# Attention ahead of two layers: q and k loaded in token order, block-shaped score products, and another memory map

### Which function is being tuned?

```python
k_sum = k.reshape(B, H, nb, block, D).max(axis=3)
v_sum = v.reshape(B, H, nb, block, D).mean(axis=3)
scores_l = np.where(mask_l, scale * q @ k.T, -1e9)
scores_s = scale * np.einsum('bhsd,bhnd->bhsn', q, k_sum) + np.log(block)
a = softmax(np.concatenate([scores_l, scores_s], axis=-1))
x = a @ np.concatenate([v, v_sum], axis=2)      # then heads side by side
y = (silu(x @ w_gate) * (x @ w_val)) @ w_out
h = y @ w_in; out = (P(h) / Q(h)) @ w2_out      # cubic over quadratic
```

### What was edited?

- q and k tiles are loaded token by token, the heads side by side (256 contiguous bytes for a head), in two loads of 128 tokens with a semaphore each. v tiles are loaded as before.
- One copy of 128 partitions moves a whole PSUM bank. Queries are copied by ScalarE alone, which multiplies them by `SCALE`, into `qT` without zero blocks.
- A head's scores are one product on 64 rows into 64 partitions. The mask product carries the log term; the separate log product is gone.
- The maximum is negated by its own instruction, and the instruction that scaled it is gone.
- Order at the start: keys, first queries, scores 0, then the value sums.
- `w_out` of the first layer has memory of its own and is loaded in four parts within the steps; gate and value weights come in column halves. Places of most tensors move.

```diff
-                sp.dma_start(nat[m % NAT].rearrange("p h r d -> p h (r d)"),
-                             {"q": q, "k": k, "v": v}[kind][b, :, t * TILE:(t + 1) * TILE, :].rearrange(
-                                 "h (p r) d -> p h (r d)", r=2)
-                             ).then_inc(nat_in[m % NAT], 16)
+                rows = {"q": q, "k": k, "v": v}[kind][b, :, t * TILE:(t + 1) * TILE, :]
+                if kind == "v":
+                    sp.dma_start(nat[m % NAT].rearrange("p h r d -> p h (r d)"),
+                                 rows.rearrange("h (p r) d -> p h (r d)", r=2)).then_inc(nat_in[m % NAT], 16)
+                else:
+                    sp.dma_start(nat_all[:, m % NAT, 0:DM].rearrange("p (h d) -> p h d", h=H),
+                                 rows[:, 0:P, :].rearrange("h p d -> p h d")).then_inc(nat_in[m % NAT], 16)
+                    sp.dma_start(nat_all[:, m % NAT, DM:2 * DM].rearrange("p (h d) -> p h d", h=H),
+                                 rows[:, P:TILE, :].rearrange("h p d -> p h d")).then_inc(nat_second_in[m % NAT], 16)
...
-        WEIGHTS_BEHIND = [5, 7, 9, 10, 15, 17, 18, 19, 20]
+        WEIGHTS_BEHIND = [4, 5, 6, 7, 8, 9, 10, 11, 14, 15, 16, 17, 18, 19, 20, 21, 12, 13, 22, 23]
...
-            sp.wait_ge(scores_ready, N_G)
-            sp.dma_start(w1o_slots, out_rows).then_inc(w1o_in, 16)
...
-                        for i in range(2 if b or r == 0 else 1):
-                            nc.scalar.copy(kT[b % 2][r * D:(r + 1) * D, :, t * TILE + i:(t + 1) * TILE:2],
-                                           bank[i * D:(i + 1) * D]).then_inc(k_copied, 1)
+                        nc.scalar.copy(tokens_of(kT[b % 2], t, r), bank).then_inc(k_copied, 1)
...
-                        nc.scalar.copy(on_diagonal(n, 0, r), bank[0:D].rearrange("p h (i c) -> p i h c", i=GT)
-                                       ).then_inc(q_copied[0], 1)
+                        nc.scalar.mul(tokens_of(qT[:, n % 2], 0, r), bank, SCALE).then_inc(q_copied, 1)
...
-                        nc.vector.tensor_copy(on_diagonal(n, 1, r), qk_bank(bank_of[half])[D:P].rearrange(
-                            "p h (i c) -> p i h c", i=GT)).then_inc(q_copied[1], 1)
...
-                nc.vector.reduce_max(top[:, g % 3, :], score_bank(g)[:, :, 0:KEYS], AX_X).then_inc(max_ready, 1)
-                dve.wait_ge(max_ready, g + 1)
                 if g >= 3:
                     dve.wait_ge(exp_ready, HP * (g - 2))
-                nc.vector.tensor_scalar(bias[:, g % 3, :], top[:, g % 3, :], -SCALE, None,
-                                        ALU.mult).then_inc(bias_ready, 1)
+                nc.vector.reduce_max(bias[:, g % 3, :], score_bank(g)[:, :, 0:KEYS], AX_X,
+                                     negate=True).then_inc(bias_ready, 1)
...
-                mm(bank[:, :, 0:KEYS], ident_b[:], masks[:, kind, :].unsqueeze(1).to_broadcast([P, HP, KEYS]),
+                mm(bank[:, :, 0:KEYS], spread[:], masks[:, kind, :].unsqueeze(1).to_broadcast([P, HP, KEYS]),
                    start=True, stop=False)
-                mm(bank[:, :, TK:KEYS], ones_b[:], log_b[:], start=False, stop=False)
+                at = slice((g % GT) * TQ, (g % GT + 1) * TQ)
                 for h in range(HP):
-                    last = mm(bank[:, h, 0:KEYS], q_diag[:, (g // GT) % 2, g % GT, h, :], k_win[:, g % KS, h, :],
-                              start=False, stop=(h == HP - 1))
+                    for a in range(2):
+                        half = slice(a * D, (a + 1) * D)
+                        last = mm(bank[a * TQ:(a + 1) * TQ, h, 0:KEYS], qT[half, (g // GT) % 2, h, at],
+                                  k_win[half, g % KS, h, :], start=False, stop=(h == HP - 1))
...
-            for half in halves_at(-1):
-                if half == ("v", 0, 0, 0):
-                    pe.wait_ge(consts_ready, 2 + 3 + 6 + 1)
+            for kind, n in START[:NTILE + 1]:
+                for half in halves(kind, n):
+                    use_half(half)
+            pe.wait_ge(masks_ready, 8)
+            scores(0)
+            pe.wait_ge(avg_ready, 1)
+            for half in halves("v", 0):
                 use_half(half)
-            scores(0)
             scores(1)
+            for half in halves("v", 1):
+                use_half(half)
```

More of the change, by code:

```diff
@@ L81, in attention_and_two_layers @@
         x_words = KT * T
-        raw_words = 2 * DM + FT1 * DM + 2 * KT * F1
-        raw_at = 2 * x_words
-        w_in_at = raw_at + raw_words
+        att_at = 2 * x_words
+        att_words = KT * F2 + 4 * DM
+        w1o_at = att_at + att_words
+        gv_at = w1o_at + FT1 * DM
+        w_in_at = gv_at + 2 * KT * F1
         w_o_at = w_in_at + 8 * DM
[L86 to L89, removed]
+        hid_at = w_o_at + 4 * DM
+        tmp_at = hid_at + 4 * TOKENS
+        map_words = tmp_at + 6 * TOKENS
         sb("map", [P, map_words])
@@ L98, in attention_and_two_layers @@
         y2 = place("y2", 0, [P, KT, T])
-        raw = place("raw", raw_at, [P, raw_words])
+        w1o_raw = place("w1o_raw", w1o_at, [P, FT1 * DM])
+        gv_raw = place("gv_raw", gv_at, [P, 2 * KT, F1])
         w_in = place("w_in", w_in_at, [P, 2, 2, 2 * DM], F32R)
@@ L102, in attention_and_two_layers @@
         hid = place("hid", hid_at, [P, 2, 2, TOKENS], F32R)
[L103 to L115, removed]
+        tmp = place("tmp", tmp_at, [P, 3, 2, TOKENS])
+        w2i_raw = place("w2i_raw", att_at, [P, KT, F2])
+        w2i_low = place("w2i_low", att_at, [P, KT, F2], F32R)
+        w2o_at = att_at + KT * F2
+        w2o_raw = place("w2o_raw", w2o_at, [P, FT2 * DM])
+        w2o_low = place("w2o_low", w2o_at, [P, FT2 * DM], F32R)
+        w2o_high = place("w2o_high", w2o_at + FT2 * DM, [P, FT2 * DM], F32R)
+        w2i_high = place("w2i_high", w2o_at + 2 * FT2 * DM, [P, FT2 * DM], F32R)
+        EARLY2 = 4
+        assert w2o_at + EARLY2 * DM == w1o_at and w2o_at + 3 * FT2 * DM == w_o_at
+        att = place("att", att_at, [P, att_words])
         used = [0]
@@ L120, in carve @@
             used[0] += n
[L121 to L128, removed]
+            assert used[0] <= att_words
+            return att[:, used[0] - n:used[0]]
+        kT0 = place("kT0", w_o_at, [P, HP * S])
+        assert HP * S <= 4 * DM + 2 * TOKENS
+        kT = [kT0[:].rearrange("p (h s) -> p h s", h=HP), carve(HP * S).rearrange("p (h s) -> p h s", h=HP)]
+        k_sum = carve(2 * HP * NS).rearrange("p (b h s) -> p b h s", b=2, h=HP)
+        k_win = carve(KS * HP * KEYS).rearrange("p (s h c) -> p s h c", s=KS, h=HP)
         v_win = carve(VS * DM).rearrange("p (s n) -> p s n", s=VS)
-        q_diag = carve(2 * GT * HP * P).rearrange("p (s i h c) -> p s i h c", s=2, i=GT, h=HP)
-        nat = [place.rearrange("p (h r d) -> p h r d", h=H, r=2)
-               for place in (carve(2 * DM), raw[:, 0:2 * DM], w1o_raw[:, k_win_end:k_win_end + 2 * DM])]
+        qT = carve(2 * HP * TILE).rearrange("p (s h c) -> p s h c", s=2, h=HP)
         probs = carve(3 * HP * KEYS).rearrange("p (s h c) -> p s h c", s=3, h=HP)
[L137 to L143, removed]
+        pT = carve(HP * P).rearrange("p (h c) -> p h c", h=HP)
+        nat_all = place("nat", tmp_at, [P, NAT, 2 * DM])
+        nat = [nat_all[:, m, :].rearrange("p (h r d) -> p h r d", h=H, r=2) for m in range(NAT)]
         ident = sb("ident", [P, P])
-        ident_b = sb("ident_b", [P, P], BF16)
-        ones_b = sb("ones_b", [P, P], BF16)
+        spread = sb("spread", [P, P], BF16)
         masks = sb("masks", [P, 3, KEYS], BF16)
-        log_b = sb("log_b", [P, HP, NS], BF16)
         avg = sb("avg", [P, NTILE, NS])
-        top = sb("top", [P, 3, HP])
         bias = sb("bias", [P, 3, HP])
@@ L189, in attention_and_two_layers @@
         ident_ready = sem("ident_ready")
-        q_zeroed = [sem(f"q_zeroed{i}") for i in range(2)]
         win_ready = sem("win_ready")
         sums_placed = sem("sums_placed")
-        consts_ready = sem("consts_ready")
+        masks_ready = sem("masks_ready")
+        avg_ready = sem("avg_ready")
         const_step = sem("const_step")
         nat_in = [sem(f"nat_in{i}") for i in range(NAT)]
+        nat_second_in = [sem(f"nat_second_in{i}") for i in range(NAT)]
         v_in = [sem(f"v_in{i}") for i in range(VS)]
@@ L198, in attention_and_two_layers @@
         k_copied = sem("k_copied")
-        k_odd_copied = sem("k_odd_copied")
+        k_second_copied = sem("k_second_copied")
         k_summed = sem("k_summed")
-        q_copied = [sem(f"q_copied{i}") for i in range(2)]
+        q_copied = sem("q_copied")
         v_summed = sem("v_summed")
@@ L215, in attention_and_two_layers @@
         xl_ready = sem("xl_ready")
-        w1_in = sem("w1_in")
-        w1o_in = sem("w1o_in")
+        w1_in = [sem(f"w1_in{i}") for i in range(2)]
+        w1o_in = [sem(f"w1o_in{i}") for i in range(2)]
         w2_in_s = sem("w2_in_s")
-        w2o_in = [sem(f"w2o_in{i}") for i in range(3)]
+        w2o_in = [sem(f"w2o_in{i}") for i in range(2)]
```

(139 more changed lines are left out.)

3 lines of the change are left out of this document (removed).

### What did one profiled run look like?

One profiled execution on the slowest core, in us unless ns is written; L12 is line 12 of the kernel. 1 busy time (PEld: TensorE's weight loads), 2 busy tenths in 40 slices (PEclk: granted clock), 3 DMA queues, 4 the chain that ended last, 5 costly groups with the idle time before them and its releaser, 6 DMA issues.

```text
span 679.8 us, 9721 instructions
## 1 busy us (share of the span) xinstructions
PE 645.0 (95%) x3288; PEld 526.5 (77%) x3288; DVE 383.5 (56%) x581; ACT 357.2 (53%) x705; POOL 284.4 (42%) x237
## 2 busy tenths in 40 slices
PE   5788889999999999999999997999989999999997
PEld 3576577788888888888888886888868888778885
DVE  5688775333324222224233339888876777587775
ACT  4487465222223222223222257888876766776775
POOL 5234354544444444444444445777622222222221
PEclk9999999999999999999999998999989999999999
DMA  7789477500000000000000060000010000100001
GB/s 197 190 223 251 129 210 244 232 0 0 0 0 1 0 0 0 0 0 0 0 0 0 0 216 1 0 1 1 0 63 0 1 1 0 63 0 1 0 1 62
DMA packets 44906, 35.50 MB, mean 52 GB/s; under 512 B 19792, under 2 KB 38224, under 8 KB 44368
## 3 DMA queue, kind: packets, MB, share of 16 engines
q1 hardware_dynamic: 44880, 35.13, 17.1%
HBM read 31.98 MB, written 3.15 MB: 52 GB/s over the span
## 4 chain that ended last, share of the span: by engine, by line
PE 71%; DVE 16%; ACT 6%; issue 3%; DMA 3%; POOL 1%; DVEq 0%; ACTq 0%; SPq 0%; POOLq 0%
PE psum L1031 9%; PE psum L1032 9%; PE psum L1033 9%; PE psum L1111 5%; PE psum L1112 5%; PE psum L1113 5%; PE psum L1005 5%; PE psum L1006 5%; PE psum L1004 5%; PE psum L1095 4%; PE psum L1096 4%; PE psum L1094 4%; ACT arena L562 2%; DMA raw<-in_moe_w_out 2%; DVE psum L871 2%
## 5 line engine op out<-in xcount | busy, mean ns | idle before, releaser
L808 DVE TENSOR_TENSOR arena<-psum,arena 128x512 f32<-128x512 f32 x36 | 24.9, 691 | 189.7 <-PE psum L1033 189.7
L502 POOL TENSOR_TENSOR arena<-arena 128x512 f32<-128x512 f32 x48 | 62.7, 1307 | 148.1 <-ACT arena L644 147.7
L446 POOL TENSOR_TENSOR w_in<-raw,w_in 128x1024 fp32r<-128x1024 f32 x36 | 86.4, 2400 | 71.8 <-ACT w_in L554 71.8
L1031 PE MATMUL psum<-xh,w_in 128*128 (+1 forms) x288 | 112.5, 391 | 1.0 <-POOL w_in L446 1.0
L1033 PE MATMUL psum<-xh,w_in 128*128 (+1 forms) x288 | 112.1, 389 | 0.0
L1032 PE MATMUL psum<-xl,w_in 128*128 (+1 forms) x288 | 112.1, 389 | 0.0
L596 ACT CAST w_o<-raw 128x512 fp32r (+1 forms) x36 | 22.3, 623 | 126.8 <-PE psum L1006 126.1
L1111 PE MATMUL psum<-w2o_high,hid 128*128 128x512 f32 x192 | 76.5, 399 | 8.8 <-DVE hid L891 8.8
L446 POOL TENSOR_TENSOR w_o<-raw,w_o 128x512 fp32r<-128x512 f32 x36 | 46.5, 1294 | 85.5 <-ACT w_o L596 85.5
L1112 PE MATMUL psum<-w2o_low,hid 128*128 128x512 f32 x192 | 75.9, 396 | 0.0
L1113 PE MATMUL psum<-w2o_high,hid 128*128 128x512 f32 x192 | 75.8, 395 | 0.0
(11 more groups left out here) (92 smaller groups left out, 1245.4 us busy)
## 6 DMA issues: line engine op xcount, KB each, us to landing
raw<-in_moe_w_out SPq DMA_DIRECT2D x2, 3072.0 KB, 12.1
arena<-in_v SPq DMA_DIRECT2D x24, 192.0 KB, 4.1
arena<-in_moe_w_in SPq DMA_DIRECT2D x1, 4096.0 KB, 14.3
raw<-in_moe_w_gate SPq DMA_DIRECT2D x4, 768.0 KB, 6.0
raw<-in_moe_w_val SPq DMA_DIRECT2D x4, 768.0 KB, 5.6
out<-y SPq DMA_DIRECT2D x12, 256.0 KB, 2.1
raw<-in_q SPq DMA_DIRECT2D x5, 512.0 KB, 4.5
raw<-in_v SPq DMA_DIRECT2D x4, 512.0 KB, 4.9
```

The source lines that it names most:

```text
L446: nc.gpsimd.tensor_tensor(dst[LO], src, dst[HI].bitcast(F32), ALU.subtract).then_inc(lo_done, 1)
L1031: mm(bank, wh, xh[:, m, tok], start=(m == 0), stop=False)
```

### What were the times without the change?

| | |
|---|---|
| median of 3 runs | 682.04 us (681.9 to 682.89) |
| profiled execution, its span | 681.92 us, 679.8 us |
| PE (TensorE matmul) busy | 645.0 us, 95% |
| DVE (VectorE), ACT (ScalarE), POOL (GpSimd) busy | 383.5, 357.2, 284.4 us |
| granted TensorE clock | 0.995 of full speed |
| chain that ended last | PE 71%, DVE 16%, ACT 6%, issue 3%, DMA 3% |
| DMA packets, all / under 512 B | 44906 / 19792 |

### What was predicted before the run?

The VectorE-ScalarE chain was taken to bound the attention steps, with TensorE close behind and the DMA queue filling. Of some 24 us off the chain, 8 kept in steps, 2 at start, 1 at end: 682 - 11 = 671 us, 80% range 661 to 679.

### Faster or slower?

Change in run time: -0.46%.

The changed kernel takes 678.84 us (median of 20 runs, 675.17 to 682.07) against 682.6 us (20 runs, 680.21 to 684.78). The ratio is 0.9954, 95% interval 0.9940 to 0.9968: faster by 0.46%, about 3.1 us (the two medians alone are 3.8 us apart). The profiled executions differ by a little less, span 677.3 against 679.8 us.

What follows compares the result with a forecast made beforehand.

Steps and rivals of the forecast that it cites:

- A shorter chain in each step: VectorE-ScalarE path in the 24 attention steps: scaling removed, 12.7 us, and 12 half query bank copies removed, 8.3 us.
- TensorE soon sets the step: Last stretch of the attention: TensorE has 3 us of idle in 18, so its own work soon sets the step.
- About 2 us at the start: Start of the attention: first scores no longer wait for two tiles of value sums, worth about 2 us.
- About 1 us behind the attention: Behind the attention: w_out load no longer starts at its end; TensorE busy 4.89 of 6 us, so only about 1 us.
- About 8 us kept in the steps: Attention steps: of some 24 us taken off the chain, about 8 kept, as TensorE and the DMA queue limit the rest.
- The volume: DMA queue: 77.5 us busy plus added packets and w_out load make about 95 us of transfers before the attention's end.
- The way to the other side: Score products in the steps: if halves do not overlap, 0.97 us per step doubles, ending near 690 us; slower 0.08.
- Small packets: Loads of twelve q and k tiles: 1,024 packets more each, at most 24 us, by bytes nothing; 12 us taken.

### Why the forecast of 671 us was right in direction and wrong in size

The kernel gained 3.1 us of the 11 that were forecast, 0.46%; at 678.84 us it lies at the very edge of the range given, 661 to 679. The main cause is the queue of loads: the redesign made the attention's own work in its 24 steps some 10 us shorter, and tiles and value windows that came too late took all of it back. With the second query tile loaded in its turn the kernel took 673.7 us; with the w_out loads moved behind the value windows as well, 670.9; with q and k also in packets of 512 bytes instead of 256, 665.1. The last of these puts tokens and heads in the wrong places, so its output is not the attention's, but it runs the same instructions on as many bytes. That is 13.7 us between the changed kernel at 678.84 us and the same work fed in time: 5.1 for one tile's place in the queue, about 2.8 for w_out's place, 5.8 for small packets.

**A shorter chain in each step.** Right in kind, and counted too high. The step said that the scaling of the maximum (0.53 us) goes from the path between VectorE and ScalarE in all 24 steps, 12.7 us, and that 12 copies of query banks on VectorE go too, 8.3 us. In the late steps it is so: they went from 3.02 to 2.49 us, that term to the digit. But over the whole attention the chain before holds only 5.2 us of scaling and 5.5 us of these copies (5.5% and 5.9% of the chain from 16 to 110 us); in many steps the path runs elsewhere. That sum, some 11 us, is close to what the steps gave once the queue was out of the way: the time from the first to the last maximum went from 83.13 to 73.11 us, 10 us. So close a match is in part luck, since TensorE, and not this path, sets many of the steps now. With the order mended and the small packets kept it was 76.51.

**TensorE soon sets the step.** Right: in the changed kernel the chain from 36 to 51 us is TensorE's products alone, and with orders and packets mended TensorE is busy 39.7 of the 40 us from 30 to 70.

**About 2 us at the start.** Right, and more: the first maximum came 3.4 us earlier (16.77 against 20.17). With 512-byte packets it came at 14.4, so the small packets took 2.3 us there: the mask product ahead of the first scores starts 1.3 us sooner (13.06 instead of 14.37), and the score passes take 1.04 us instead of 1.87. The view shows a granted clock of 1.00 in both, so why they were slow there is open.

**About 1 us behind the attention.** Right: 575.5 against 576.5 us from the last maximum to the end; in the traces of all the variants of the changed kernel it is 574.2 to 575.8 us, and 577.7 in the one of the kernel before. TensorE was busy 13.80 of 14 and 4.89 of 6 us there before (102 to 116 and 116 to 122 us), and 14.00 and 5.61 after, and so it gave little that w_out no longer arrives last.

**About 8 us kept in the steps.** This is the step that failed: the forecast gave the full queue a price only as a total, and put the waits of TensorE for single loads at nothing. From the first to the last maximum the changed kernel took 84.99 us, 1.9 us more than before. The volume had been forecast well: about 95 us of transfers ahead of the attention's end, and measured were 92.2% of 105 us, 96.8. Twelve microseconds were forecast for the packets; between two variants with equal bytes (23.60 MB; 54,208 packets with the query tile in its turn, 41,920 with packets of 512 bytes) the share was 91.3 and 81.5%, 10.3 us. The fault was to set that total against the whole length of the attention. The queue carries it only when slots are free and when it is not blocked by an earlier load: its share was 0.67 and 0.61 from 20 to 40 us, then 1.15 from 50 to 70. What was lost lies in two places, and the forecast had read neither the order of the loads nor when each tile is first used, though the code has both; the change itself gives the second query tile its late place.

- One wait from 25.8 to 30.5 us for the second query tile. Its load was put behind the third query tile, whose slot is freed only at 22.7 us because value sums now follow the first scores, and behind three value windows. The granted clock of TensorE fell to 0.50 in the wait and stayed there to 35 us; the same 16 score passes took 1.80 us at 32.85 us and 0.97 at 37.44. Both the wait and the slow clock went away with the tile in its turn, 5.1 us.
- One stretch at the second batch's value tiles, steps 12 to 15: 17.5 us against 14.1 before. There TensorE stood idle 1.12 and 1.22 us until value windows landed and 1.92 us for the last value tile. That tile goes out at 66.4 us, right behind the first of two w_out loads (0.79 MB each) and after eight loads of gate and value weights (as many bytes as the kernel before has there in four), and takes 9.3 us to land; the second w_out load lies ahead of the last query tile. With w_out later the stretch was 15.3 us in the changed kernel, and the wait for the value tile was gone; with 512-byte packets it was 15.2, and the waits for windows were gone; with both, and the query tile in its turn, 13.3.

The Trainium skill, "TensorE: Matmul & The Clock Gate", section "What's actually happening", says that the clock is throttled by default and that activity releases it. The trace agrees: behind 4.7 us of idle TensorE the granted clock is 0.50, the level of 1.2 GHz, from 30 to 35 us, and after that work it is 1.00, the level of 2.4 GHz, from 36 us on.

**The way to the other side**, scores that take twice as long because the halves of the array don't overlap (690 us), did not happen: 16 passes on 64 rows and 64 partitions took 0.97 us, as 8 passes on 128 had. The Trainium skill, "TensorEngine Tiling (Array Packing)", section "Key Properties", says that tiles operate independently and can load weights and multiply in parallel; the trace agrees, with 61 ns from pass to pass (0.97 us / 16) where it had been 121 ns, while one pass lasts as long as before (281 ns, before 282).

**Small packets.** The kernel before with q and k in 256-byte packets took 682.46 us beside 682.48 for itself (ratio 0.9978 to 1.0020), while the redesigned kernel gains 4.9 us by going to 512 bytes, and 5.8 once its order is mended. So small packets cost nothing measurable in the kernel before and some 5 us in the redesigned one. Between the two kernels with mended order, with 256 and with 512 bytes, 2.3 us lie at the start, where the first keys are waited for, 0.5 in the next three steps and 2.9 in steps 12 to 15, where the waits for value windows (1.88 and 1.04 us) are gone. That the kernel before escapes because its steps are longer and its queue has gaps (73.8% busy) fits, but no run shows it alone. The Trainium skill, "DMA: Bandwidth & Descriptors", section "Why small descriptors are slow (HBM only)", gives a 256-byte descriptor 8 cycles for its data and 3 of fixed overhead; by that estimate two of them cost 22 cycles where one of 512 bytes costs 19, 16% more. The runs show more, and the measurement decides: in the first 20 us, with 184 GB/s in both, the share of the engines was 0.93 with 256 bytes and 0.67 with 512, 39% more.

Not settled: how much of the 5.1 us is the wait and how much the slow clock, since no run separated them. By an estimate from the chain, the five groups of products from 30.48 to 35.69 us took 5.2 us, and the same five take 2.8 us at 42.27, so the clock cost about 2.4 us beside a wait of 4.7; some of the sum was made up again later. And w_out's place is not resolved from zero by the times, neither alone (1.5 us) nor on top of the other order (2.8); the traces give it 1.6 to 2.3 us in steps 12 to 15.

### What carries over to other kernels?

A queue that issues in order has to be read as a schedule: for each load, when its slot is free, what stands ahead of it, and when it is first used. The total of its busy time says only that a gain is possible, and when a change makes the engines faster or alters the order in which buffers are read, the loads have to be ordered anew. Late loads that nothing needs yet belong behind the last load that something waits for, and a load that must still wait for its slot does not belong ahead of one whose slot is free and which is needed first.

### What did the runs show that had not been expected?

Splitting a product of 128 rows into two on half the rows and half the partitions cost no time (16 passes in 0.97 us, mean of one 281 ns against 282), and so the zero blocks and their copies could go for nothing.

The price of the same bytes in half-size packets depends on the place: 13.4 ns of one engine for each added packet over the first 105 us (9.8% of 105 us x 16, over 12,288 packets), 7.5 ns over the same time in the kernel before (79.0 instead of 73.8%, over 11,653 packets, with 0.28 MB less), about 20 ns in the first 20 us, where four q and k tiles are 4,096 more packets (0.26 x 20 us x 16 = 83 us).

The share of busy time of the transfers stayed above 1 (1.15 and 1.16) over whole stretches of 10 us, so a share near 1 in such a row is not the most that the engines show.
